# Turning the centred rows by a transposing transfer of 16-bit halves instead of TensorE

**Profiler page.** The page is one execution under the profiler, slowest core; times in us unless marked ns, Lnnn a source line. Parts: engine busy times, 40 slices in busy tenths (PEclk is TensorE's granted clock), DMA queues, the critical chain, the costliest instruction groups (busy, mean ns, idle before and its releaser), DMA issues.

```text
span 1224.6 us, 23150 instructions
## 1 busy us (share of the span) xinstructions
PE 1200.6 (98%) x8140; PEld 1179.0 (96%) x8140; DVE 797.8 (65%) x2194; ACT 659.4 (54%) x1735; POOL 422.4 (34%) x541
## 2 busy tenths in 40 slices
PE   6899999999999999999999999999999999999998
PEld 5799999999999999999999999999999999999998
DVE  4555565777666587655557777765656777766654
ACT  5355544444476666444555655644444666565554
POOL 0133342343344354333333355421213344533331
PEclk9899999999999999999999999999999999999999
DMA  8857432233445442223323323221222322322220
GB/s 288 261 168 213 155 125 74 93 117 119 142 146 174 133 138 79 81 91 122 124 76 115 103 94 104 73 89 59 91 71 83 95 91 92 102 87 88 88 69 31
DMA packets 85948, 139.16 MB, mean 114 GB/s; under 512 B 11256, under 2 KB 53859, under 8 KB 85788
## 3 DMA queue, kind: packets, MB, share of 16 engines
q1 hardware_dynamic: 78216, 118.67, 30.5%
q0 software_dynamic: 7616, 18.99, 4.8%
HBM read 81.37 MB, written 59.03 MB: 115 GB/s over the span
## 4 chain that ended last, share of the span: by engine, by line
PE 94%; DMA 2%; DVE 1%; POOL 1%; SPq 1%; ACT 1%; issue 0%; ACTq 0%; POOLq 0%
PE bank L809 20%; PE bank L810 9%; PE bank L790 8%; PE bank L797 7%; PE bank L798 7%; PE bank L794 7%; PE bank L791 7%; PE bank L869 5%; PE bank L813 4%; PE bank L905 4%; PE bank L843 2%; PE bank L928 2%; PE bank L812 2%; PE bank L889 2%; PE bank L926 1%; PE bank L851 1%
## 5 line engine op out<-in xcount | busy, mean ns | idle before, releaser
L1189 DVE SCALAR_TENSOR_TENSOR ht<-bank,ht 128x384 fp32r<-128x384 f32 x528 | 293.8, 556 | 358.0 <-ACT ht L1000 354.0
L1000 ACT ACTIVATE ht<-bank 128x384 fp32r<-128x384 f32 x528 | 259.2, 491 | 487.4 <-PE bank L798 486.9
L809 PE MATMUL bank<-w,ht 128*128 128x384 f32 x1320 | 419.3, 367 | 0.5 <-DVE ub L1197 0.2
L810 PE MATMUL bank<-w,ht 128*128 128x192 f32 x1320 | 330.4, 250 | 0.0
L1436 POOL TENSOR_TENSOR ub<-ub,tmp 128x576 f32<-128x576 f32 x87 | 124.5, 1430 | 438.6 <-DVE ub L1197 298.3
L809 PEld LDWEIGHTS bank<-w,ht 128*128 128x128 f32 x1320 | 248.5, 188 | 3.7 <-issue 2.7
L810 PEld LDWEIGHTS bank<-w,ht 128*128 128x128 f32 x1320 | 251.8, 191 | 0.0
L790 PE MATMUL bank<-uth,w1h 128*128 128x384 f32 x528 | 188.8, 358 | 0.0
L797 PE MATMUL bank<-uts,w1s 128*128 128x384 f32 x528 | 178.8, 339 | 0.6 <-DVE uts L1222 0.6
L794 PE MATMUL bank<-utl,w1h 128*128 128x384 f32 x528 | 178.6, 338 | 0.5 <-DVE utl L1214 0.5
L791 PE MATMUL bank<-uth,w1l 128*128 128x384 f32 x528 | 178.4, 338 | 0.0
(11 more groups left out here) (121 smaller groups left out, 2016.6 us busy)
## 6 DMA issues: line engine op xcount, KB each, us to landing
ub<-x_two SPq DMA_DIRECT2D x44, 288.0 KB, 3.0
mix<-mixed SPq DMA_DIRECT2D x44, 288.0 KB, 3.3
out<-ub SPq DMA_DIRECT2D x43, 288.0 KB, 2.2
xin<-in_x SPq DMA_DIRECT2D x12, 864.0 KB, 6.9
x_conv<-xin SPq DMA_DIRECT2D x12, 756.0 KB
f1t<-f_copy SPq DMA_DIRECT2D x44, 198.0 KB, 2.4
vch<-v_split SPq DMA_DIRECT2D x42, 192.0 KB, 2.6
mixed<-rowk SPq DMA_DIRECT2D x88, 74.2 KB
```

The source lines that it names most:

```text
L809: e.matmul(dn[t][:, 0:2 * D], hh, w2[ph][:, m, :], start=(m == 0), stop=False)
L810: mm = e.matmul(dn[t][:, 0:D], hl, w2[ph][:, m, 0:D], start=False, stop=False)
L1000: e.activation(hth[q % 4], up[q % 3][:, 0:TOK], ACT.Relu).then_inc(act_h, 1)
L1189: e.scalar_tensor_tensor(htl[q % 4], up[q % 3][:, 0:TOK], 0.0, hth[q % 4].bitcast(F32), ALU.max, ALU.subtract).then_inc(dve_l, 1)
```

**Starting point.**

| | before |
|---|---|
| time, median of 3 runs | 1225.4 us |
| profiled execution, own time | 1226.46 us |
| its span in the profile | 1224.6 us |
| TensorE busy | 1200.6 us (98%) |
| VectorE busy | 797.8 us (65%) |
| ScalarE busy | 659.4 us (54%) |
| GpSimd busy | 422.4 us (34%) |
| mean granted TensorE clock | 0.997 |

**Computes.**

```python
# attention-like part: softmax taps, causal, per head -> x
# first phase
h = x.transpose(0, 2, 1) @ U @ V
u = x + h.transpose(0, 2, 1)
x = u + np.maximum(u @ w_ch1, 0.0) @ w_ch2          # 192 -> 768 -> 192
# second phase, other weights
X = np.fft.fft(np.fft.fft(x, axis=1), axis=2)
u = x + np.real(X)
mu = np.mean(u, axis=-1, keepdims=True)
var = np.mean((u - mu) ** 2, axis=-1, keepdims=True)
un = (u - mu) / np.sqrt(var + 1e-06)
out = u + np.maximum(un @ w_ch1, 0.0) @ w_ch2
# batch 4, sequence 4224, d_model 192
```

**Modification.** All blocks of the second phase but (1, 0, 0) and (1, 3, 0), 42 in number, are turned without TensorE. GpSimd splits the centred rows (now in two buffers) into low and high 16-bit halves, 1,280 per partition (`apart`); SyncE issues one transposing transfer from SBUF to SBUF of ten 128 x 128 tiles of halves (`turn_halves`); GpSimd joins the turned halves into 32-bit numbers (`together`); ScalarE and VectorE take high and low parts from there. Mixing sum, statistics and centring of such a block come about one block earlier, the loaded blocks have six buffers for five, and the halves, the turned halves and the joined rows have one buffer each.

```diff
-UR = 5
+UR = 6
...
-        un_first = sb("un_first", [128, TB, 128], F32)
-        un_rest = sb("un_rest", [128, TB * 64], F32)
+        halves = sb("halves", [128, 10 * 128], U16)
+        turned = sb("turned", [128, 10, 128], U16)
+        un_first = sb("un_first", [128, 2, TB, 128], F32)
+        un_rest = sb("un_rest", [128, 2, TB * 64], F32)
...
+        with nc.sbuf_tensor("whole", [128, TOK + 256], F32) as whole:
+            pass
...
+        def by_dma(n):
+
+            return phase(n) == 1 and blocks[n] not in ((1, 0, 0), (1, B - 1, 0))
+
+        def dma_count(n):
+
+            return sum(by_dma(v) for v in range(n))
...
-                if m == 2 and nx is not None:
+                if m == 2 and nx is not None and not by_dma(nx):
                     fill_both("turn", nx, True)
...
-            if blocks[n] in ((1, 0, 0), (1, B - 1, 0)):
-                return 5
-            return 4 if phase(n - UR) == 0 and blocks[n - UR][2] == NB - 3 else 0
+            return 0 if by_dma(n) else 5
...
+            def turn_halves(n):
+                k = dma_count(n)
+                e.wait_ge(pool_halves, k + 1)
+                wait(e, pool_whole, k)
+                e.dma_start_transpose(turned[:], halves[:]).then_inc(turn_in, 16)
...
+                    if m == 2 and n + 2 <= LAST and by_dma(n + 2):
+                        turn_halves(n + 2)
...
-                if m == 0:
+                dma = by_dma(n)
+                if m == 0 and dma:
+                    e.wait_ge(act_turned, dma_count(n) + 1)
+                elif m == 0:
                     copied(e, ("turn", n, 0))
                 e.matmul(o, w1h[ph][:, c], uth[:, par], start=True, stop=False)
                 e.matmul(o, w1l[ph][:, c], uth[:, par], start=False, stop=False)
-                if m == 0:
+                if m == 0 and dma:
+                    e.wait_ge(dve_turned, dma_count(n) * 2 + 1)
+                elif m == 0:
                     taken(e, ("turn", n, 0))
                 e.matmul(o, w1h[ph][:, c], utl[:, par], start=False, stop=False)
-                if m == 0:
+                if m == 0 and dma:
+                    e.wait_ge(dve_turned, dma_count(n) * 2 + 2)
...
+            def whole_high(n):
+                par = n % 2
+                wait(e, pe_up, (n - 1) * M6)
+                e.wait_ge(pool_whole, dma_count(n) + 1)
+                copy(uth[:, par], whole[:, 0:TOK])
+                copy(outer_tiles(uts, par, 0), whole[0:64, TOK:TOK + 256].rearrange("p (t q) -> p t q", t=2))
+                copy(uts[64:128, par, 128:256], whole[64:128, TOK:TOK + 128]).then_inc(act_turned, 1)
...
+                if count(n) > 1:
+                    before = at[(1, (count(n) - 2) // NB, (count(n) - 2) % NB)]
+                    if by_dma(before):
+                        e.wait_ge(pool_halves, dma_count(before) + 1)
+                    else:
+                        full(e, ("turn", before, 1))
...
-                    if m == 2 and nx is not None:
+                    if m == 2 and nx is not None and not by_dma(nx):
                         turn(nx)
...
+                    if m == 1 and nx is not None and by_dma(nx):
+                        whole_high(nx)
...
+                    if m == 0 and ahead(n, 2) is not None and by_dma(n + 2):
+                        centre_rest(n + 2)
+                    if m == 3 and ahead(n, 2) is not None and not by_dma(n + 2):
                         deviation(n + 2)
                         centre(n + 2)
-                    if m == 4 and ahead(n, 2) is not None:
+                    if m == 4 and ahead(n, 2) is not None and not by_dma(n + 2):
                         centre_rest(n + 2)
+                    if m == 5 and ahead(n, 3) is not None and by_dma(n + 3):
+                        deviation(n + 3)
+                        centre(n + 3)
...
+            def whole_low(n):
+                par = n % 2
+                e.wait_ge(act_turned, dma_count(n) + 1)
+                e.tensor_tensor(utl[:, par], whole[:, 0:TOK], uth[:, par].bitcast(F32), ALU.subtract).then_inc(dve_turned, 1)
+                e.tensor_tensor(outer_tiles(uts, par, 64), whole[0:64, TOK:TOK + 256].rearrange("p (t q) -> p t q", t=2),
+                                outer_tiles(uts, par, 0).bitcast(F32), ALU.subtract)
+                e.tensor_tensor(uts[0:64, par, 128:256], whole[64:128, TOK:TOK + 128],
+                                uts[64:128, par, 128:256].bitcast(F32), ALU.subtract).then_inc(dve_turned, 1)
...
+                    if m == 1 and ahead(n, 2) is not None and not by_dma(n + 2):
                         statistics(n + 2)
-                    if m == 2 and ahead(n, 2) is not None:
+                    if m == 2 and ahead(n, 2) is not None and not by_dma(n + 2):
                         aggregate(n + 2)
                         less_mean(n + 2)
-                    if m == 2 and nx is not None:
+                    if m == 3 and ahead(n, 3) is not None and by_dma(n + 3):
+                        statistics(n + 3)
+                    if m == 4 and ahead(n, 3) is not None and by_dma(n + 3):
+                        aggregate(n + 3)
+                        less_mean(n + 3)
+                    if m == 2 and nx is not None and by_dma(nx):
+                        whole_low(nx)
+                    elif m == 2 and nx is not None:
                         turned_low(nx)
...
+            def apart(n):
+
+                k = dma_count(n)
+                wait(e, turn_in, k * 16)
+                e.wait_ge(act_un, (count(n) + 1) * TB * 2)
+                first = un_first[:, count(n) % 2].bitcast(U16).rearrange("p t (c h) -> p h t c", h=2)
+                rest = un_rest[:, count(n) % 2].bitcast(U16).rearrange("p (t c h) -> p h t c", h=2, t=TB)
+                e.tensor_copy(halves[:, 0:768].rearrange("p (h t c) -> p h t c", h=2, t=TB), first)
+                pairs = halves[:, 768:1280].rearrange("p (h x t c) -> p h x t c", h=2, x=2, t=2)
+                e.tensor_copy(pairs[:, :, 0], rest[:, :, 0:2])
+                for t in range(2):
+                    last = e.tensor_copy(pairs[:, :, 1, t], rest[:, :, 2])
+                last.then_inc(pool_halves, 1)
+
+            def together(n):
+
+                k = dma_count(n)
+                e.wait_ge(turn_in, (k + 1) * 16)
+                if k == 0:
+                    e.wait_ge(v_stored[3], 16)
+                wait(e, act_turned, k)
+                wait(e, dve_turned, k * 2)
+                e.tensor_copy(whole[:, 0:TOK].bitcast(U16).rearrange("p (q h) -> p h q", h=2),
+                              turned[:, 0:6].rearrange("p (h t) q -> p h (t q)", h=2))
+                e.tensor_copy(whole[:, TOK:TOK + 256].bitcast(U16).rearrange("p (q h) -> p h q", h=2),
+                              turned[:, 6:10].rearrange("p (h t) q -> p h (t q)", h=2)).then_inc(pool_whole, 1)
+
...
-                    if m == 0 and ahead(n, 2) is not None:
+                    if m == 0 and ahead(n, 2) is not None and not by_dma(n + 2):
                         add_mixed(n + 2)
                     if m == 1 and nx is not None and phase(nx) == 1:
                         refine(nx)
+                    if m == 1 and n + 2 <= LAST and by_dma(n + 2):
+                        apart(n + 2)
+                    if m == 2 and ahead(n, 3) is not None and by_dma(n + 3):
+                        add_mixed(n + 3)
+                    if m == 5 and n + 2 <= LAST and by_dma(n + 2):
+                        together(n + 2)
```

More of the change, by code:

```diff
@@ L9 @@
 I32 = mybir.dt.int32
+U16 = mybir.dt.uint16
 ALU = mybir.AluOpType
@@ L410, in program @@
          mix_in,
-         mix_added, dve_bs, dve_mv, act_sd, dve_r0, pool_rc, pool_r) = [sem(n) for n in (
+         mix_added, dve_bs, dve_mv, act_sd, dve_r0, pool_rc, pool_r,
+         pool_halves, turn_in, pool_whole, act_turned, dve_turned) = [sem(n) for n in (
             "ld_cw ld_u ld_id ld_back dve_tl dve_xf ld_mir ld_tab ld_tabs cw_ready last_sum last_out eps_set taps_zero taps_set "
@@ L416, in program @@
             "mix_in "
-            "mix_added dve_bs dve_mv act_sd dve_r0 pool_rc pool_r").split()]
+            "mix_added dve_bs dve_mv act_sd dve_r0 pool_rc pool_r "
+            "pool_halves turn_in pool_whole act_turned dve_turned").split()]
         pe_tb = [sem(f"pe_tb{n}") for n in range(2)]
@@ L850, in turn_centred @@
                     e.wait_ge(act_un, k * TB * 2 + t + 1)
-                    mm = e.transpose(o[:, t * 128:(t + 1) * 128], un_first[:, t, :], ident[:])
+                    mm = e.transpose(o[:, t * 128:(t + 1) * 128], un_first[:, k % 2, t, :], ident[:])
                 mm.then_inc(pe_tb[q], 1)
@@ L854, in turn_centred @@
                 e.wait_ge(act_un, (k + 1) * TB * 2)
-                e.transpose(o[:, 0:128], un_rest[:, 0:128], ident[:])
-                e.transpose(o[0:64, 128:256], un_rest[:, 128:192], ident[:]).then_inc(pe_tb[q], 1)
+                e.transpose(o[:, 0:128], un_rest[:, k % 2, 0:128], ident[:])
```

(25 more changed lines are left out.)

**Estimate beforehand.** TensorE was taken to set the time: 1225 us less 23 for the turns of 42 blocks is 1202, plus 4 for late tail joins and mirror issues gives 1206 us, range 1199 to 1252.

**After the run.** New time over old: 1.0093, so slower.

| | before | after |
|---|---|---|
| time, median | 1225.28 us (5 runs) | 1236.49 us (5 runs, 1234.71 to 1240.49) |
| ratio, 95% interval | | 1.0093 [1.0072, 1.0114] |
| TensorE busy | 1200.6 us | 1185.7 us |
| TensorE's share of the chain that ended last | 94% | 65% |

What follows compares the result with a forecast made beforehand.

Steps and rivals of the forecast that it cites:

- full saving: Whole kernel: all 23 us of TensorE's turns saved from 1225 us, giving 1202 us before allowances.
- The turns cost 0.55 us a block, 23 us for 42.: TensorE, last stretch: a slot with five turns takes 2.28 us, without 1.73; removed from 42 blocks, 23 us.
- The 10.9 us for a block before: TensorE, last stretch before the change: five plain slots and one with turns make a block of 10.9 us.
- ScalarE and VectorE read SBUF in place of PSUM, so nothing is added on them that TensorE would see.: ScalarE and VectorE, changed blocks: only the operands' source changes, so no added time that TensorE would see.
- GpSimd's turn of 9.2 us fits in a block.: GpSimd, per block: residual sum 1.4, refinement 1.3, split 1.6, transfer 3.3, join 1.6; 9.2 us, under 10.4.
- The slower way that the prediction named: Halves 3.2 us a pass, transfer 5: GpSimd's turn 14.1 us, 41 us over 11 tail blocks, about 1243; slower overall 0.40.
- The mixing sum runs inside the transfer.: GpSimd, per block: the mixing sum runs during the 3.3 us transposing transfer, adding nothing to the 9.2 us turn.

**Why the prediction was wrong.**

**The main cause.** Forecast were 1206 us, 19 less than before; measured were 1236.5, 11 more. The kernel became slower because the change also moves mixing sum, statistics and centring of a block to an earlier place, and the centring now stands in ScalarE's list right ahead of the scaled copies of the finished block. In the last batch these come 2.1 us behind ScalarE's last copy of hidden columns and not 0.4, VectorE's residual follows, and TensorE waits for the emptied bank at the block's start, up to 1.6 us, 18 us in all. With the new order alone and TensorE turning as before the kernel took 1239.7 us, 13.5 us over the kernel before (ratio 1.0106 [1.0088, 1.0124]). With the changed kernel and only the centring put behind the copies it took 1223.9 us (0.9985 [0.9975, 0.9996]): 12.6 us of time for the place of 1.3 us of ScalarE's work in each block. That is the largest single part of the 34 us between a full saving (1202 us) and the measured time, not all of them. That 13.5 and 12.6 are close does not mean that the centring is all of the 13.5 us; its place was not tried with TensorE turning.

**The turns cost 0.55 us a block, 23 us for 42.** Right for a TensorE that waits for nothing. (The 10.9 us for a block before are 11.05 measured: two of its slots take 1.82 and 1.75 us and not 1.73. The 0.55 us are not touched by this.) The two blocks at the end that have no later block to centre take 10.49 us after the change and 11.05 before, a difference of 0.56 us. In the other blocks of the last batch waits took more than that.

**ScalarE and VectorE read SBUF in place of PSUM, so nothing is added on them that TensorE would see.** This step failed. It counted the work of the two engines and not its order. The work is nearly the same (ScalarE 659.4 us busy before and 660.8 after, VectorE 797.8 and 816.6 with the same 2194 instructions); the order is not, and it added the 18 us of TensorE's waits for the residual. Read slot by slot, the diff puts deviation and centring at slot 5, and the next thing in the list is the copy that the block boundary hangs on.

**GpSimd's turn of 9.2 us fits in a block.** In the last batch it does, and the sizes were nearly right there: split 1.6 us (predicted 1.6), join 1.8 us (1.6), transfer 3.4 to 3.7 us from issue to a join that waited for it (3.3); GpSimd was idle about 2.5 us a block, waiting for VectorE. In the first batch the transfer took up to 9.3 us to the join, of which GpSimd stood waiting for 2.4. Its work is not free either: with split, join and transfer left out the changed kernel took 1227.6 us in one run, about 9 us less. The slower way that the prediction named, GpSimd's turn of 14.1 us with 3.7 us over the block in the last batch, is not what happened. So it is luck that 1236.5 us lies between its bounds of 1199 and 1252: the upper one came from that way.

**"The mixing sum runs inside the transfer."** It does, but its operands didn't arrive in time, which the prediction did not look at. The load of the mixed rows is issued at slot 0 behind the finished block's store and used at slot 2 of the same block. Issued three slots earlier it gives 2.4 us by itself (1234.1 us; the intervals of the ratios with and without it overlap) and 6.4 us once the centring is out of the way (1217.5 for 1223.9), all of it ahead of the last batch, where it does harm. With both moves the kernel takes 1217.5 us, 0.9930 [0.9914, 0.9947], 8 us of the 23.

**A collision not foreseen.** A low part is VectorE's subtraction of the turned rows' high part from the rows themselves. From PSUM the last one of a block (64 x 128) took 293 to 294 ns in every one of 44 blocks, and the one ahead of it (64 x 256) 417 to 419 ns, also in the four blocks where it ran wholly beside a GpSimd sum. From SBUF the median of the last one is 288 ns, but with the mixed rows loaded earlier it took 1.42 us when GpSimd's mixing sum of 1.45 us started just before it, and TensorE waited for low parts (6.9 us in all in the kernel with both moves). In the changed kernel itself it was 1.0 to 1.5 us in three blocks, each beside a GpSimd sum that had started before it, and 0.29 us in two where the sum started just after it. This is a cost of reading SBUF in place of PSUM, and it was counted as none. The Trainium skill, "GPSIMD Engine Reference", section 8 (Key points), says that GpSimd shares its SBUF interfaces with VectorE and that contention comes with VectorE instructions in a 2-port perf mode or with two SBUF inputs. The trace agrees for the second: the low part has two inputs in SBUF now, and one before.

**Left open.** 15 us between the kernel with both moves (1217.5 us) and the 1202 us of a full saving. The collision in the last batch (11.3 us a block against 10.49) accounts for some; the first blocks of each batch and the joins were not tried one by one.

**What to carry to other kernels.**

When a change takes work from the busiest engine, list for every other engine what its queue holds just ahead of the operation that the busiest engine waits for at a boundary: here the same work in a new order, with the turns kept, cost 13.5 us. A stage pulled one block earlier needs its loads pulled as well, or the time between issue and use is gone. Moving an operand from PSUM to SBUF can put a VectorE instruction in the way of GpSimd, as the low part here; place the two apart.

**What the runs showed of the hardware.**

- In the last batch of the changed kernel a transposing transfer of ten 128 x 128 tiles of 16-bit numbers, 320 KB from SBUF to SBUF, was there 3.4 us after its issue; the plain load of 288 KB of mixed rows has a median of 3.5 us. Its issue held SyncE for 1.34 us, for 0.34 to 0.46 us of the plain ones. In the first batch it was joined as late as 9.3 us after its issue, with SyncE held for 3.86 us of it. The Trainium skill, "Advanced Engine Details and Errata", section "X-Bar Transpose (TRN2)", says that such transfers are as fast as regular ones; the trace agrees for the landing in the last batch.
- GpSimd copies of 16-bit halves: 768 read with a step of two in 0.82 us (1.1 ns each), 768 written with a step of two in 1.06 us (1.4 ns each). The sum of 576 32-bit numbers takes 1.43 us (2.5 ns each).
- VectorE's low part of 64 x 128, read from SBUF, went from 0.29 to 1.42 us behind the start of a GpSimd sum. In the changed kernel the negation of the means (128 x 3) took 0.68 us, and not 0.17, when it began at 1152.52, beside a GpSimd copy of the join from 1152.41 to 1153.18.
- Five turns on TensorE take 0.55 us of its time, though their own spans add up to 1.03 us.
